# Relu and square of the second layer's hidden tiles: from DVE to ACT, tile by tile

### Which function is being tuned?

```python
# batch, heads, seq, head_dim = 4, 8, 576, 64: 2304 tokens of 512 features
scores = where(mask, q @ k.T / 8, -1e9)          # local or strided mask, by head
x = softmax(scores) @ v                          # (2304, 512)

def _moe_ref(x, w_gate, w_val, w_out, rms_g):    # first layer, d_ff 1536
    xn = x / rms * rms_g
    g = xn @ w_gate
    silu = g * (1.0 / (1.0 + np.exp(-g)))
    return silu * (xn @ w_val) @ w_out

def _moe2_ref(x, w_in, w_out):                   # second layer, d_ff 2048
    h = x @ w_in
    r = np.maximum(h, 0.0)
    g = r * r
    return g @ w_out
```

### What was edited?

ACT's loop over the hidden tiles now begins with tile 0, which it rectifies out of the bank; for the tiles 3, 1 and 2 it waits for DVE's combined sum, rectifies it in place, squares it in place and copies the high part. DVE's squares are gone: it keeps the combinations, the low parts and the accumulations, one of each in turn. The semaphore `hid2_done` now counts seven events a step.

```diff
-HIDDEN_ORDER = (3, 1, 2, 0)
+HIDDEN_ORDER = (0, 3, 1, 2)
...
                 act.wait_ge(product_done, PRODUCTS * n + P2)
                 if n:
                     act.wait_ge(h2_ready, 4 * n)
-                nc.scalar.activation(hid2[:, 0, :], up_ps[0][:, 0:TB], ACT.Relu).then_inc(relu11, 1)
                 if n:
                     act.wait_ge(out_done, TILES1 + TILES2 * (n - 1))
-                for i, tile in enumerate(HIDDEN_ORDER):
-                    act.wait_ge(hid2_done, 4 * n + i + 1)
+                for i, (tile, which) in enumerate(((0, None), (3, C22), (1, C21), (2, C12))):
+                    if which:
+                        act.wait_ge(combined, COMBINED * n + which)
+                        nc.scalar.activation(hid2[:, tile, :], hid2[:, tile, :], ACT.Relu).then_inc(hid2_done, 1)
+                        act.wait_ge(hid2_done, 7 * n + 2 * i)
+                    else:
+                        nc.scalar.activation(hid2[:, tile, :], up_ps[0][:, 0:TB], ACT.Relu).then_inc(relu11, 1)
+                        act.wait_ge(relu11, n + 1)
+                    nc.scalar.activation(hid2[:, tile, :], hid2[:, tile, :], ACT.Square).then_inc(hid2_done, 1)
+                    act.wait_ge(hid2_done, 7 * n + 2 * i + 1)
                     nc.scalar.activation(h2_hi[:, n % 2, tile, :], hid2[:, tile, :], ACT.Copy).then_inc(h2_hi_done, 1)
                 high_out(n)
...
-            def square(n, which, tile):
-                dve.wait_ge(combined, COMBINED * n + which)
-                nc.vector.scalar_tensor_tensor(out=hid2[:, tile, :], in0=hid2[:, tile, :], scalar=0.0, in1=hid2[:, tile, :],
-                                               op0=ALU.max, op1=ALU.mult).then_inc(hid2_done, 1)
-
-            def first_square(n):
-                dve.wait_ge(relu11, n + 1)
-                nc.vector.tensor_tensor(hid2[:, 0, :], hid2[:, 0, :], hid2[:, 0, :], ALU.mult).then_inc(hid2_done, 1)
-
...
                 combine(n, C22, hid2[:, 3, :], d, u3_sb[:, :])
-                square(n, C22, 3)
                 next_operand(middle_ops)
                 combine(n, C21, hid2[:, 1, :], b, u3_sb[:, :])
-                square(n, C21, 1)
                 combine(n, C12, hid2[:, 2, :], d, u2_sb[:, :])
-                square(n, C12, 2)
...
-                    add_bank(n - 1, 0, 0)
-                    first_square(n)
-                    add_bank(n - 1, 0, 1)
-                    low_hidden(n, 0)
-                    add_bank(n - 1, 0, 2)
-                    low_hidden(n, 1)
-                    add_bank(n - 1, 0, 3)
-                    low_hidden(n, 2)
-                    add_bank(n - 1, 1, 0)
-                    low_hidden(n, 3)
-                    add_bank(n - 1, 1, 1)
-                    add_bank(n - 1, 1, 2)
-                    next_operand(last_ops)
-                    add_bank(n - 1, 1, 3)
+                    for i in range(4):
+                        add_bank(n - 1, 0, i)
+                        low_hidden(n, i)
+                    for i in range(4):
+                        add_bank(n - 1, 1, i)
+                        if i == 2:
+                            next_operand(last_ops)
```

### What did one profiled run look like?

One profiled execution on the slowest core, in us unless ns is written; L12 is line 12 of the kernel. 1 busy time (PEld: TensorE's weight loads), 2 busy tenths in 40 slices (PEclk: granted clock), 3 DMA queues, 4 the chain that ended last, 5 costly groups with the idle time before them and its releaser, 6 DMA issues. The chain is left out here.

```text
span 983.9 us, 15481 instructions
## 1 busy us (share of the span) xinstructions
PE 945.6 (96%) x5224; PEld 849.6 (86%) x5224; DVE 736.1 (75%) x1252; ACT 387.1 (39%) x730; POOL 505.7 (51%) x401
## 2 busy tenths in 40 slices
PE   7989999999999999899999998999999999899998
PEld 5868878878788888688888887989898999899998
DVE  6865557746667655766855569998989998989886
ACT  4743344443354433334322333334433434333431
POOL 2444354535437455353333457666666767576651
PEclk9999999999999999999999999999999999999999
DMA  7613323342332222222222212222223212142211
GB/s 219 194 49 106 115 66 102 110 129 74 127 101 78 97 92 83 83 75 64 65 64 64 71 47 66 64 64 65 65 65 118 70 57 77 51 142 64 64 44 64
DMA packets 44356, 84.00 MB, mean 85 GB/s; under 512 B 5008, under 2 KB 6416, under 8 KB 44304
## 3 DMA queue, kind: packets, MB, share of 16 engines
q1 hardware_dynamic: 43872, 82.95, 27.0%
q10 hardware_dynamic: 432, 0.43, 0.2%
HBM read 78.64 MB, written 4.72 MB: 85 GB/s over the span
## 5 line engine op out<-in xcount | busy, mean ns | idle before, releaser
L401 POOL TENSOR_TENSOR w_lo<-raw_w,w_hi 128x512 fp32r<-128x512 f32 x168 | 222.6, 1345 | 300.2 <-ACT w_hi L850 300.2
L615 PE MATMUL bank<-x_hi,w_hi 128*128 128x384 f32 (+3 forms) x816 | 295.2, 362 | 9.0 <-DVE x_lo L1114 3.6
L615 PE MATMUL bank<-x_hi,w_lo 128*128 128x384 f32 (+3 forms) x816 | 290.7, 356 | 0.0
L615 PE MATMUL bank<-x_lo,w_hi 128*128 128x384 f32 (+3 forms) x816 | 290.4, 356 | 0.0
L615 PEld LDWEIGHTS bank<-x_hi,w_hi 128*128 128x128 f32 x816 | 154.4, 189 | 25.8 <-DVE x_lo L1114 4.3
L615 PEld LDWEIGHTS bank<-x_hi,w_lo 128*128 128x128 f32 x816 | 154.5, 189 | 15.8
L615 PEld LDWEIGHTS bank<-x_lo,w_hi 128*128 128x128 f32 x816 | 154.6, 189 | 13.9
L615 PE MATMUL bank<-w_hi,w2o_hi 128*128 128x384 f32 x384 | 130.4, 340 | 8.9 <-DVE acc L1207 8.2
L401 POOL TENSOR_TENSOR w2o_lo<-raw_w,w2o_hi 128x512 fp32r<-128x512 f32 x48 | 68.6, 1449 | 122.4 <-ACT w2o_hi L850 122.4
L615 PE MATMUL bank<-w_hi,w2o_lo 128*128 128x384 f32 x384 | 128.4, 334 | 0.0
L615 PE MATMUL bank<-w_lo,w2o_hi 128*128 128x384 f32 x384 | 128.4, 334 | 0.0
(11 more groups left out here) (78 smaller groups left out, 1426.8 us busy)
## 6 DMA issues: line engine op xcount, KB each, us to landing
raw_w<-weights SPq DMA_DIRECT2D x240, 256.0 KB, 2.7
q_sb<-qT SPq DMA_DIRECT2D x16, 288.0 KB, 3.5
k_sb<-kT SPq DMA_DIRECT2D x32, 144.0 KB, 3.6
v_sb<-v_local SPq DMA_DIRECT2D x8, 390.0 KB, 4.7
out<-acc SPq DMA_DIRECT2D x2, 1536.0 KB, 6.8
v_sb<-v_strided SPq DMA_DIRECT2D x8, 325.0 KB, 4.0
out<-acc SPq DMA_DIRECT2D x4, 384.0 KB, 2.5
mask_sb<-consts_bf ACTq DMA_DIRECT2D x1, 224.0 KB, 3.9
```

Of the source, the lines that this page charges most:

```text
L401: nc.gpsimd.tensor_tensor(lo, raw_w[:, i, :], hi.bitcast(F32), ALU.subtract).then_inc(w_split[i], 1)
L615: mm = nc.tensor.matmul(ps[:, 0:width], w[:, col:col + P], x, start=(first and p == 0), stop=(last and p == 2), skip_group_check=True)
```

### How long did it take before?

| | before |
|---|---|
| time, median of 3 | 989.13 us |
| profiled execution, its own time | 985.66 us |
| its span | 983.9 us |
| PE matmul busy | 945.6 us (96%) |
| DVE busy | 736.1 us (75%) |
| ACT busy | 387.1 us (39%) |
| GpSimd (POOL) busy | 505.7 us (51%) |
| mean granted clock of TensorE | 0.996 of full speed |

### Did it help?

The kernel now needs 2.2% less time.

The kernel after takes 965.54 us (median of 5 runs, 964.47 to 969.93), the kernel before 988.26 us in the same series (985.72 to 990.17). The ratio is 0.9778, with a 95% interval of 0.9761 to 0.9795: 22.7 us less.

The account below looks back on a forecast made before the run. The prediction took PE to set the second layer's pace, held up by DVE running behind. Of 16 us of named stalls it took 13 as recovered: 989.1 - 13 = 976 us, range 969 to 983 us.

Parts of the forecast that it names:

- The direction and the place: Second layer: PE stands still because DVE runs behind in steps that also prepare operands; faster by over 0.5%, chance 0.88.
- 16 us of named stalls: Second layer's weight loads: 11.6 us waiting for DVE's accumulations, 4.3 us for operands' low parts; 13 us taken as recovered.
- The check by step times: Second layer's p1 copies: 16.4 us a step against 15.6 us of matmuls, so PE stands still 17 us over 23 steps.
- a crowded step: Second-layer step that also prepares operands: DVE had over 18 us of work for 15.6 us and gets about 15.
- the relief: DVE, each step: three squares of 0.92 us and one of 0.55 us go, 3.3 us a step.
- Order: DVE's queue in the second layer: no accumulation stands behind a square or behind relu11 any more; no size of its own.
- the room: ACT, second layer: waits for P1 about 4.2 us a step, enough for 3.7 us of added relus and squares.
- a late p1: ACT's dependent operations outrun its slack, p1 about 1 us late a step, about 996 us; slower by over 0.5%: chance 0.04.

### Why was the prediction wrong?

**The direction and the place were right.** In the second layer PE stood still because DVE was behind with the accumulations (its additions out of the output banks, which free them) and with the next operands' low parts. The change took that away: the weight loads' named waits in the layer fell from 25.2 to 3.1 us, and the kernel from 988.26 to 965.54 us.

**The step that failed is the size of the stalls.** The prediction set out from 16 us of named stalls and took 13 of them as recovered. These waits had been read from 640 us on, but the layer begins at 580 us. Over the whole layer the weight loads waited 25.2 us (13.5 for accumulations, 4.3 for the operands' low parts, 3.2 for the p1 copy, 1.7, 1.4 and 1.1 for others): 8.4 us lie before 640 us. The share taken back was 22.1 of 25.2 us, not far from the 13 of 16 expected; the same share of 25.2 us would have given 968.6 us.

**The check by step times gave 17 us for a reason of its own.** Its rate was right: 15.6 us for a step's 90 matmuls, and the last pair's steps take 15.60 us in both kernels. But it held all 23 intervals between p1 copies (ACT's copies of a step's first product) against 15.6 us, and in the first PE has no `down2` to do, only twelve narrow matmuls of the first layer in its place. That interval takes 11.29 us in the kernel after. First it, then a full step of the last pair in the kernel before (window, its length, busy time of PE, weight loads, DVE, ACT and GpSimd with counts, granted clock, DMA share, GB/s):

```profile
585.59:596.88 11.29, 11.25 (x68) 10.80 (x66) 8.41 (x15) 10.61 (x22) 6.17 (x4) 1.00 0.16 46
```

```profile
863.93:879.53 15.60, 15.60 (x92) 15.60 (x91) 13.38 (x21) 5.90 (x11) 10.32 (x10) 1.00 0.29 87
```

Held against 22 x 15.60 + 11.3 = 354.5 us, the kernel before (376.8 us) lost at least 22 us, and the kernel after (356.2 us) 1.7 us. About as much as that is the price of a lower granted clock in its second interval, 0.90 of full speed over 17.66 us, so some 1.8 us (an estimate; the kernel before shows 0.92 over 20.12 us there).

**It had too much work on DVE as well, and too little relief.** It put a crowded step, one that also prepares operands, at over 18 us of DVE work before and about 15 after. Only the layer's second interval had more than 18 us of it (19.46). The same later step in the kernel before and in the kernel after:

```profile
748.19:765.90 17.71, 16.43 (x91) 15.47 (x91) 16.55 (x23) 6.51 (x13) 11.57 (x9) 1.00 0.30 97
```

```profile
739.38:754.98 15.60, 15.60 (x92) 15.60 (x91) 11.16 (x19) 10.10 (x20) 11.45 (x10) 1.00 0.45 164
```

DVE had 16.55 us of work and has 11.16. The prediction counted the squares, 3.3 us a step, as the relief; DVE's busy time fell by (342.3 - 233.6)/23 = 4.7 us a step. So it expected operand work to go on delaying accumulations, and nearly none did.

**What it missed is DVE's collision with GpSimd.** It read the squares' mean of 0.92 us as what they cost, and left the low parts (a tile minus its high part, 965 ns each) out of the relief. Both are operations of 0.55 to 0.56 us that wait for a running GpSimd operation whenever both their inputs lie in SBUF: 25 of the 72 squares of the three combined tiles started beside GpSimd and took 1.49 us, the other 47 took 0.56. The squares' own work is four times 0.56, 2.2 us a step; the rest of the 4.7 us, about half, is time in which DVE no longer waits for GpSimd (an estimate from these figures). With DVE's program untouched and four of GpSimd's subtractions a step cut to 16 columns, the kernel took 970.38 us instead of 988.8: 18 us of the 23, with the low parts at 624 instead of 961 ns (that kernel leaves out most of the weights' low parts). With three operations of the old squares' form put into the kernel after it took 985.77 us; with the same three reading one input from PSUM, 967.14 us. And with all squares kept on DVE but two of them placed behind the last combination, 977.29 us.

The low parts profit in the kernel after though their work is the same. By the median over the steps the first and the last of a step's four began 9.8 and 14.2 us after its p1 copy, and GpSimd on the output weights at 10.6 us; now they begin at 7.8 and 10.9 us and GpSimd at 11.0. DVE being on time did a part of that and the new order another: with three squares on ACT and the old order, as fast a kernel (965.86 us), 42 of the 96 low parts still started beside GpSimd, against 4.

**Load counts as well.** The squares of tiles 1 and 2 had hardly ever met GpSimd (0.56 and 0.58 us on the mean). With them alone on ACT, 1.1 us a step of plain work, the kernel took 970.33 us, less than with tile 3's alone (977.04 us), which had collided the most (1.51 us on the mean). Tile 0's square alone on ACT, 0.6 us a step, gave 982.12 us. The single moves add up to 37 us, and together they give 23: once DVE keeps up, more relief buys nothing. So the cause shown is DVE's time in the crowded steps, made up of its own work and of waits for GpSimd, and relief from either side gives most of the gain. How much each move owes to its own work and how much to shifting what comes later against GpSimd was not separated.

**Order played no part in the time.** With accumulations and low parts in turn, tile 0's square earlier and all squares on DVE the kernel took 989.89 us; with three squares on ACT and the old order it took 965.86 us.

**ACT had the room, but less than claimed.** It was said to have about 4.2 us a step of wait for P1. It took over 3.4 us of busy time a step at no visible cost to PE, and its wait for P1 fell only from 84.7 to 73.7 us, because its waits for DVE's squares, 88 us in the layer, went away. But with eight further squares a step, 4.2 us, the kernel took 1001.24 us: the low parts waited 82.5 us for ACT and held up the accumulations queued behind them. With the low parts moved behind those, it still took 994.41 us, and PE then waited 18.8 us for the p1 copy. ACT was not full even so, busy 292 of 382 us: it waited 83.7 us for the sums that GpSimd makes after the output weights' low parts, which in turn wait for ACT's high parts. This loop took 16.5 us a step, where PE needs 15.60. The added squares lengthened ACT's part of it, from the first hidden tile's rectification to the output weights' high parts, from 6.10 to 9.39 us, so without them the loop would take about 13.2 us, and the kernel after would have some 2.4 us a step of room: an estimate, not tried. The rival named in the prediction, a late p1, is thus real, but begins beyond what this change asks for.

### What carries over to other kernels?

When an operation's mean is well above its shortest time, look in the timeline at what GpSimd does meanwhile, before you price it: part of the mean is waiting, which can go away or come back when either engine's work shifts. An operation with two SBUF inputs can be taken off DVE, given a PSUM input, or put where GpSimd stands idle; placing two of the squares so, with no work removed, gave 11.7 us here, half of what moving all of them gave. Relief in plain work helps just as well, and neither is worth anything once the engine keeps up. Count stalls over the whole stage that the change touches, and when you hold step times against a rate, see that every interval holds the same work. Before you load an engine that seems to have room, look for a loop in which it and another engine wait for each other: the loop's length is the limit, and not the engine's busy time.

### What did the runs show of the hardware?

A DVE operation with both inputs in SBUF, issued while GpSimd subtracts two SBUF tiles, does not slow down in proportion: it waits for GpSimd's operation to end and then needs about its own time (2.73 us instead of 0.56, ending 0.41 us after GpSimd). All 25 squares and all 68 low parts of the kernel before that started beside a GpSimd operation ended 0.41 to 0.47 us after it. The same form with one input in PSUM kept a mean of 556 ns over 69 uses, 47 of them started beside GpSimd, and accumulations out of PSUM 547 to 557 ns in both kernels. The Trainium skill says this in "SBUF — State Buffer", section "Who interferes with whom": with two SBUF inputs a Vector instruction's second input comes through the interface shared with GpSimd, and the one that comes second blocks. These traces agree.

It goes the other way as well: GpSimd's 1024-column subtraction, 2.40 us by itself, shows 3.12 us where a 0.96 us DVE operation with two SBUF inputs started beside it, as in the kernel after:

```profile
633.19 0.96 DVE L1121 TENSOR_TENSOR x_lo<-acc,x_hi 128x768 fp32r<-128x768 f32 x1
```

```profile
633.30 3.12 POOL L427 TENSOR_TENSOR w_lo<-s_raw,w_hi 128x1024 fp32r<-128x1024 f32 x1
```
